# Last scores and memory products on quarters of the TensorE array, and a reordered first expert step

### What is the reference?

```python
# attention with a memory: B, H, S, D = 4, 8, 576, 64
scores = scale * np.matmul(q, k.transpose(0, 1, 3, 2))      # causal, softmax over keys
a = softmax(np.where(causal, -1e9, scores))
local = np.matmul(a, v)
q_p = phi(q)                                                # phi(x) = elu(x) + 1
mem_out = (q_p @ M_prev) / (q_p @ z_prev + 1e-6)            # M_prev: D x D per head
x = g * mem_out + (1 - g) * local                           # -> 2304 tokens x 512
# first expert layer, d_ff = 1024
h = x @ w_in
solu = h * softmax(h)
x = (layer_norm(solu) * g_ln) @ w_out
# second expert layer, d_ff = 1536
out = (sigmoid(x @ w_gate) * (x @ w_val)) @ w_out2
```

### What does the change do?

Three things. (1) The four matmuls of the tail tile ran on two quarters of the array (rows and columns 0 to 63 for head 0, 64 to 127 for head 1), two on each. Now the second half of the keys uses operands loaded a second time with the two heads' partitions exchanged (`turned`), so that the four matmuls use four different quarters. Four more transfers for each pair bring `turned`. (2) The memory's product used five pairs of records on the whole array with a block-diagonal operand. It becomes twenty 64 x 64 matmuls of 66 columns, each head writing a PSUM bank of its own, and `scale_memory` goes by heads, not by groups of tiles. `mz` comes in one transfer, not two. (3) In the step of the first expert tile (t = 0) the tail scores, their maximum and exponential move forward into the middle of the step, one transposed block moves from ScalarE to VectorE, and parts of the splitting of `w_out` are placed elsewhere; at t = 1 the transposes of the expert tile come after the weighting of v.

```diff
+    def act_fills(g):
+        if g < HP:
+            return list(range(NF))
+        return [0, 2, 5, 6] if g == HP else [0, 2, 4, 5, 6]
...
         def memory_part(g, n):
-            tiles = (MAIN, ST - MAIN)[n]
...
-            return o[:, 0:tiles * 2 * VC].rearrange("p (i h c) -> p i h c", i=tiles, h=2)
+            return o[:, 0:ST * VC].rearrange("p (i c) -> p i c", i=ST)
...
+            def load_turned(g):
+                for n in range(2):
+                    to, of = slice(n * D, n * D + D), slice((1 - n) * D, (1 - n) * D + D)
+                    sp.dma_start(turned[to, 0:REST],
+                                 q[bass.ds(g, 1), of, FULL * P:S].rearrange("o p s -> (o p) s")).then_inc(turned_in, 16)
+                    sp.dma_start(turned[to, REST:REST + HALF],
+                                 k[bass.ds(g, 1), of, HALF:S].rearrange("o p s -> (o p) s")).then_inc(turned_in, 16)
...
+                if 0 < g < PAIRS:
+                    sp.wait_ge(s_ready, NU * g)
+                    sp.wait_ge(turned_in, TURNED_IN * g)
+                    load_turned(g)
...
             sp.wait_ge(zeros, 1)
             load_mz(0)
+            load_turned(0)
             load_v(0)
... (ScalarE, step)
-                if t:
+                if t > 1:
                     moe_ln(t - 1)
                 keep_both(g - 2)
+                if t == 1:
+                    moe_ln(t - 1)
...
+                for f in W2_HI_TILE.get(g, ()):
+                    split_w2(f)
+                if t == 0:
+                    exp_tile(g, 8)
                 keep_pt(g - 1, 0)
                 keep_pt(g - 1, 2)
                 moe_exp(t)
-                keep_pt(g - 1, 4)
+                if 4 in act_fills(g - 1):
+                    keep_pt(g - 1, 4)
... (VectorE, step)
+                if t == 0:
+                    split_w2(W2_LO_TILE[g][0])
+                    unit_max(g, 6)
+                    split_w2(W2_LO_TILE[g][1])
                 keep_pt(g - 1, 1)
...
                 keep_pt(g - 1, 3)
+                if t == 0:
+                    keep_pt(g - 1, 4)
... (TensorE)
                     o = s_tile(g, TAIL_TILE)
-                    for a in range(2):
-                        for h in range(2):
-                            r = slice(h * D, h * D + D)
-                            last = mm(o[r, a, :], qkT[r, g % 2, 0, FULL * P:S], qkT[r, g % 2, 1, a * HALF:(a + 1) * HALF],
-                                      start=True, stop=True)
+                    for h in range(2):
+                        r = slice(h * D, h * D + D)
+                        mm(o[r, 0, :], qkT[r, g % 2, 0, FULL * P:S], qkT[r, g % 2, 1, 0:HALF],
+                           start=True, stop=True, skip_group_check=True)
+                    for h in range(2):
+                        r, other = slice(h * D, h * D + D), slice((1 - h) * D, (1 - h) * D + D)
+                        last = mm(o[r, 1, :], turned[other, 0:REST], turned[other, REST:REST + HALF],
+                                  start=True, stop=True, skip_group_check=True)
...
-                for n in range(2):
-                    o = memory_part(g, n)
-                    part = part_tiles(n)
-                    for i in range(part.start, part.stop):
-                        last = mm(o[:, i - part.start, :, :], phi[:, i * P:(i + 1) * P], mz[:, :, :], start=True, stop=True)
-                    last.then_inc(mem_ready, 1)
+                for i in range(ST):
+                    for c in range(2):
+                        to, a = slice(c * D, c * D + D), i * P + c * D
+                        for n in range(2):
+                            r = slice(n * D, n * D + D)
+                            last = mm(memory_part(g, n)[to, i, :], phi[r, a:a + D], mz[r, 0:VC], start=True, stop=True,
+                                      skip_group_check=True)
+                            if i == ST - 1 and c == 1:
+                                last.then_inc(mem_ready, 1)
... (TensorE, step)
+                if t > 1:
                     moe_transpose(t - 1)
+                elif t == 1:
+                    pe.wait_ge(u_ok, t)
                 weighted(g - 2)
+                if t == 1:
+                    moe_transpose(t - 1)
...
+                if t == 0:
+                    scores(g, 3)
                 moe_hidden(t, 12, 18)
...
-                if g < PAIRS:
+                if t and g < PAIRS:
                     scores(g, 3)
```

More of the change, by code:

```diff
@@ L39, in attn_moe_kernel @@
     VC = D + 2
-    MAIN = 3
     BOTH = 2
@@ L69, in attn_moe_kernel, with dve_fills @@
     PT_COLS = 512 * (NF - 1) + P * len(FILLS[-1])
[L70 to L75, removed]
+    def act_fills(g):
+        if g < HP:
+            return list(range(NF))
+        return [0, 2, 5, 6] if g == HP else [0, 2, 4, 5, 6]
+    def dve_fills(g):
+        return [n for n in range(NF) if n not in act_fills(g)]
     def act_copies(g):
-        return NF * min(g, ACT_PAIRS) + NA * max(g - ACT_PAIRS, 0)
+        return sum(len(act_fills(i)) for i in range(g))
     def dve_copies(g):
-        return ND * max(g - ACT_PAIRS, 0)
+        return sum(len(dve_fills(i)) for i in range(g))
     assert FULL == 4 and NB == 9 and NF == 7
@@ L123, in attn_moe_kernel @@
         v_raw = s1("v_raw", [P, ST, 2, D], F32)
-        mz = s1("mz", [P, 2, VC], F32)
+        mz = s1("mz", [P, D + 8], F32)
         qkT = s1("qkT", [P, 2, 2, S], F32)
+        turned = s1("turned", [P, REST + HALF], F32)
         qexp = s1("qexp", [P, S], F32)
@@ L129, in attn_moe_kernel @@
         memo = s1("memo", [P, ST, 2, D], F32)
-        nrm_w = s1("nrm_w", [P, ST, 2], F32)
-        c_mem = s1("c_mem", [P, ST, 2], F32)
+        nrm_w = s1("nrm_w", [P, 2, ST], F32)
+        c_mem = s1("c_mem", [P, 2, ST], F32)
         p_nat = [s1(f"p_nat{b}", [P, P_COLS], F32) for b in range(2)]
@@ L144, in attn_moe_kernel @@
         mask_tail = s1("mask_tail", [P, S], F32)
-        used = (ST * 2 * D + 2 * VC + 4 * S + 2 * S + ST * P + ST * 2 * D + 4 * ST + 2 * P_COLS + PT_COLS + 64 + PAIRS * NB
+        used = (ST * 2 * D + D + 8 + 4 * S + REST + HALF + 2 * S + ST * P + ST * 2 * D + 4 * ST + 2 * P_COLS + PT_COLS + 64 + PAIRS * NB
                 + H + 2 * H + 2 * HEADS + FULL * P + S)
@@ L230, in memory_part @@
                 o = t_bk[n]
-            return o[:, 0:tiles * 2 * VC].rearrange("p (i h c) -> p i h c", i=tiles, h=2)
-        def part_tiles(n):
-            return (slice(0, MAIN), slice(MAIN, ST))[n]
+            return o[:, 0:ST * VC].rearrange("p (i c) -> p i c", i=ST)
         def h_banks(even):
@@ L285, in attn_moe_kernel @@
         k_in = sem("k_in")
+        turned_in = sem("turned_in")
         v_in = sem("v_in")
@@ L369, in attn_moe_kernel @@
         V_IN = 16 * 2
-        MZ_IN = 16 * 2
+        MZ_IN = 16
+        TURNED_IN = 16 * 4
         def wait(eng, s, value):
@@ L396, in attn_moe_kernel @@
         W1_LO_MEM, W1_LO_PHI = {2: (1,), 3: (3,)}, {1: (0,), 2: (2,)}
-        W2_HI_MID, W2_HI_END = {4: (0, 1)}, {4: (2, 3, 4), 5: (5, 6, 7)}
+        W2_HI_MID, W2_HI_TILE, W2_HI_END = {4: (0, 1)}, {5: (5, 6)}, {4: (2, 3, 4), 5: (7,)}
         W2_LO_PHI, W2_LO_TILE = {4: (0, 1)}, {5: (2, 3, 4), 6: (5, 6, 7)}
@@ L425, in load_v @@
                 sp.dma_start(v_raw[0:REST, FULL, :, :].rearrange("p h d -> p (h d)"), rows[FULL * P:S, :]).then_inc(v_in, 16)
+            def load_turned(g):
[5 more added lines that the diff above has]
+                                 k[bass.ds(g, 1), of, HALF:S].rearrange("o p s -> (o p) s")).then_inc(turned_in, 16)
             def load_mz(g):
-                for n in range(2):
-                    sp.dma_start(mz[n * D:n * D + D, n, 0:D + 1],
-                                 mz_rows[bass.ds(g, 1), n * D:n * D + D, :].rearrange("o d e -> (o d) e")).then_inc(mz_in, 16)
+                sp.dma_start(mz[:, 0:D + 1], mz_rows[bass.ds(g, 1), :, :].rearrange("o d e -> (o d) e")).then_inc(mz_in, 16)
             def step(g):
@@ L776, in step @@
                 moe_exp(t)
-                keep_pt(g - 1, 4)
+                if 4 in act_fills(g - 1):
+                    keep_pt(g - 1, 4)
                 keep_pt(g - 1, 5)
+                if t == 0:
+                    keep_pt(g - 1, 6)
                 moe_square(t)
-                keep_pt(g - 1, 6)
-                if g < PAIRS:
+                if t:
+                    keep_pt(g - 1, 6)
+                if t and g < PAIRS:
                     exp_tile(g, 8)
@@ L841, in _ @@
             nc.vector.memset(half[:, :], -0.5)
-            nc.vector.memset(mz[:, :, :], 0.0).then_inc(zeros, 1)
+            nc.vector.memset(mz[:, :], 0.0).then_inc(zeros, 1)
             nc.vector.memset(phi[:, S:ST * P], 1.0)
@@ L902, in scale_memory @@
             def scale_memory(g, n):
-                part = part_tiles(n)
-                tiles = part.stop - part.start
                 o = memory_part(g, n)
                 dve.wait_ge(mem_ready, 2 * g + n + 1)
```

(38 more changed lines are left out.)

### What does the profiler show before the change?

One profiled execution on the slowest core, in us unless ns is written; L12 is line 12 of the kernel. 1 busy time (PEld: TensorE's weight loads), 2 busy tenths in 40 slices (PEclk: granted clock), 3 DMA queues, 4 the chain that ended last, 5 costly groups with the idle time before them and its releaser, 6 DMA issues.

```text
span 853.6 us, 14375 instructions
## 1 busy us (share of the span) xinstructions
PE 830.8 (97%) x5224; PEld 697.2 (82%) x5224; DVE 600.7 (70%) x1456; ACT 466.6 (55%) x966; POOL 39.0 (5%) x47
## 2 busy tenths in 40 slices
PE   5998999999999999999999999999999999999998
PEld 3565777777777777877889999999999999999997
DVE  7987877766667775578665777688677678666653
ACT  6987655665655553464443445565444456444443
POOL 1000000000000000121000000000000000000000
PEclk9999999999999999999999999999999999999999
DMA  6251111111110100100204211113111113111002
GB/s 200 72 171 40 35 45 45 44 44 31 43 44 22 40 17 15 50 0 2 74 26 130 93 36 40 50 50 124 50 50 34 41 51 116 58 50 50 26 0 75
DMA packets 62166, 46.56 MB, mean 55 GB/s; under 512 B 6544, under 2 KB 52624, under 8 KB 62096
## 3 DMA queue, kind: packets, MB, share of 16 engines
q1 hardware_dynamic: 62096, 45.64, 17.4%
HBM read 40.91 MB, written 4.72 MB: 53 GB/s over the span
## 4 chain that ended last, share of the span: by engine, by line
PE 92%; DVE 4%; issue 2%; ACT 2%; DMA 0%; POOL 0%; SPq 0%; DVEq 0%; ACTq 0%
PE tt_bk L1489 10%; PE tt_bk L1487 10%; PE tt_bk L1488 10%; PE m_bk L1366 9%; PE s_bk L1390 7%; PE s_bk L1245 4%; PE o_bk L1308 4%; PE tt_bk L1300 4%; PE o_bk L1390 4%; PE s_bk L1539 3%; PE s_bk L1540 3%; PE s_bk L1538 3%; PE m_bk L1539 2%; PE m_bk L1540 2%; PE s_bk L1366 2%
## 5 line engine op out<-in xcount | busy, mean ns | idle before, releaser
L1489 PE MATMUL tt_bk<-xc_hi,wc_lo 128*128 128x384 f32 x476 | 160.0, 336 | 0.0
L1487 PE MATMUL tt_bk<-xc_hi,wc_hi 128*128 128x384 f32 x476 | 159.9, 336 | 0.0
L1488 PE MATMUL tt_bk<-xc_lo,wc_hi 128*128 128x384 f32 x476 | 159.8, 336 | 0.0
L574 ACT ACTIVATE p_nat<-p_nat,negmax 128x512 f32<-128x512 f32 (+2 forms) x144 | 83.0, 578 | 62.8 <-DVE negmax L876 62.8
L1090 DVE TENSOR_TENSOR wc_lo<-wc_raw,wc_hi 128x768 fp32r<-128x768 f32 x72 | 78.3, 1088 | 31.9 <-ACT wc_hi L639 31.9
L1487 PEld LDWEIGHTS tt_bk<-xc_hi,wc_hi 128*128 128x128 f32 x476 | 89.4, 188 | 6.1
L1488 PEld LDWEIGHTS tt_bk<-xc_lo,wc_hi 128*128 128x128 f32 x476 | 89.4, 188 | 6.1
L1489 PEld LDWEIGHTS tt_bk<-xc_hi,wc_lo 128*128 128x128 f32 x476 | 89.4, 188 | 0.0
L876 DVE CUSTOM_DVE_ANT_0 p_nat<-s_bk,mask 128x384 f32<-128x384 f32 (+2 forms) x124 | 54.9, 489 | 22.9 <-PE s_bk L1245 22.5
L639 ACT CAST wc_hi<-wc_raw 128x768 fp32r<-128x768 f32 x72 | 64.5, 946 | 3.1 <-DVE wc_raw L1084 3.1
L581 ACT COPY pT<-tt_bk 128x512 f32<-128x512 f32 (+1 forms) x88 | 46.1, 552 | 31.5 <-PE tt_bk L1300 30.0
(11 more groups left out here) (211 smaller groups left out, 1796.8 us busy)
## 6 DMA issues: line engine op xcount, KB each, us to landing
wc_raw<-in_moe_w_val SPq DMA_DIRECT2D x36, 256.0 KB, 2.9
wc_raw<-in_moe_w_gate SPq DMA_DIRECT2D x36, 256.0 KB, 3.3
qkT<-in_q SPq DMA_DIRECT2D x16, 288.0 KB, 2.8
qkT<-in_k SPq DMA_DIRECT2D x16, 288.0 KB, 3.2
v_raw<-in_v SPq DMA_DIRECT2D x16, 256.0 KB, 2.7
out<-o_sb SPq DMA_DIRECT2D x15, 256.0 KB, 2.2
w_raw<-in_moe_w_out SPq DMA_DIRECT2D x12, 256.0 KB, 4.5
xT<-in_moe_w_in SPq DMA_DIRECT2D x1, 2048.0 KB, 8.7
```

Of the source, the lines that this page charges most:

```text
L574: nc.scalar.activation(p_tile(g, tile), p_tile(g, tile), ACT.Exp, bias=negmax[:, n:n + 1], scale=-1.0, accum_out=den[:, n:n + 1]).then_inc ...
L1487: mm(o, hi[:, k, c, :], xc_hi[:, j, c, :], start=start and c == 0, stop=False, skip_group_check=True)
L1488: mm(o, hi[:, k, c, :], xc_lo[:, j, c, :], start=False, stop=False, skip_group_check=True)
L1489: last = mm(o, lo[:, k, c, :], xc_hi[:, j, c, :], start=False, stop=c == 1, skip_group_check=True)
```

### How long did it take before?

| | |
|---|---|
| median of 3 runs | 855.62 us (855.41 to 857.23) |
| profiled execution | 855.62 us, span 853.6 us |
| PE (TensorE matmul) busy | 830.8 us, 97% |
| DVE (VectorE) busy | 600.7 us, 70% |
| ACT (ScalarE) busy | 466.6 us, 55% |
| chain that ended last | PE 92%, DVE 4%, issue 2%, ACT 2% |

### What was predicted before the run?

TensorE was taken to bound the kernel from about the second expert tile on. The terms -4.8 - 1.2 - 2.0 + 1.2 + 0.4 summed to -6.4 us, giving 849.2 us, range 845.0 to 853.0.

### What happened to the run time?

New time over old: 0.9908, so faster.

The changed kernel takes 848.21 us (median, 846.39 to 849.33) where the kernel before took 856.42 us in the same runs: a ratio of 0.9908, 95% interval 0.9897 to 0.992, 8.2 us less (7.9 by the ratio). The profiled execution of the changed kernel took 849.21 us, one of its longer ones.

A forecast was written before the change was run, and what follows sets the result against it.

The forecast's parts named there:

- The tail scores: Tail scores in the full steps: four quarters save about 0.48 us per pair, 4.8 us over ten pairs.
- The early pairs: Early pairs, which also wait for VectorE and ScalarE: half the tail scores' saving counted for five, 1.2 us.
- The memory's product: Forty small records at 34 ns take 1.36 us, at best 1.1; 0.1 us lost per pair, 1.2 us over twelve.
- The new order of the first expert steps: First expert tile's stretch and next step: moving tail scores forward into TensorE's idle time gives back about 2 us.
- The start: Loads at the start: four more transfers per pair delay the first loads, costing perhaps 0.4 us.
- The strongest way to the other side: Small memory matmuls do not overlap, 70 ns each, 2.8 us per pair: about 868 us; chance of slower 0.07.

### Why was the prediction right, and where its sum was not?

The forecast was 849.2 us, 845.0 to 853.0, faster. The measured time is 848.21 us, 0.8% faster than the kernel before (ratio 0.9908, 0.9897 to 0.992). The direction, the range and the bottleneck hold. The sum met the time by luck: wrong terms cancelled, above all a loss where the memory's product gained and a gain where the new order cost.

The main cause of the gain is that TensorE, which bounds the kernel from the second expert tile on, does its two small products on all four quarters of the array. With these two products alone, in the old order of the steps, the kernel took 846.84 us against 855.6 (ratio 0.9892, 0.9879 to 0.9905). Each full step fell from 24.19 to 23.21 us, which is 7.9 us over the eight steps from pair 7 to pair 15, and 1.4 us more behind that start.

Point by point:

- **The tail scores: right.** The forecast was 0.48 us for each full step, by the rate of the scores that already used four quarters. The group fell from 1.12 to 0.64 us; with the tail scores alone changed, a full step is 0.46 us shorter and the kernel took 852.64 us. The rate itself gives 0.57 us for 288 columns, and the forecast put 0.6 to 0.65 without saying why. An estimate from the rows fits: 0.11 us of the 1.02 belong to the work on the whole array that follows, and (1.02 - 0.11) x 288/512 + 0.11 is 0.62 us.
- **The early pairs: wrong.** Half of the gain was counted for five of them, 1.2 us. Nothing came: in the changed kernel pair 5 starts 0.2 us earlier than before, and those 0.2 us are there by pair 2; from pair 2 to pair 5 it is 39.8 us in both. TensorE's shorter work became waiting for ScalarE's copies of the turned probabilities (5.1 us of such waits before, 7.9 us after, in the first 352 us).
- **The memory's product: wrong in size and sign.** The step that failed is the one that took the fastest 64-column records in view, 34 ns each, as a floor for the new ones. Those records are 128 rows high and 64 columns wide, so at most two run side by side: in the trace two start within 7 ns and the next two 58 ns after them. The new ones are 64 x 64 and go round all four quarters, four starting together every 58 ns. So the 34 ns were the price of a record with two side by side, and with four it halves. Forty took 0.70 us, 17.5 ns each, and with the scores in front shorter by 0.11 us the saving is 0.5 us a step, not a loss of 0.1. Changed alone, the product gave 4.5 us (851.1 us; 5.2 us by the ratio). Turned so that only two quarters can run side by side, the same forty records took 1.09 us, 27 ns each, and the kernel 3.6 us more (850.44 for 846.84). Over ten to eleven steps the term is a gain of about 5 to 5.5 us; the forecast had a loss of 1.2 us.
- **The new order of the first expert steps: wrong in sign.** It was to give 2 us back. Alone it made the kernel slower, 858.99 us, ratio 1.0031 (1.0018 to 1.0043). On top of the two products it cost 1.4 us in the medians (848.21 for 846.84), which the intervals of the ratios don't separate. The forecast looked at the idle time in the stretch and not at what released the work behind it. The step of tile 0 did end 1.9 us earlier. But the step after it hangs on a chain over ScalarE, GpSimd and VectorE to the normalized rows of tile 0, and these were ready at 88.1 us, not at 86.5: moving the tail scores into the first layer's product pushed that product's end back by about 0.6 us, and VectorE's normalization took 1.80 us for 0.81. The split of these rows ended 1.6 us later as well. And with v weighted ahead of the transposes of these rows, only 2.1 us of TensorE's work were left to cover the split, for 5.5 before, so TensorE reached the memory's product at 90.3 us and waited 3.1 us. Then TensorE ran at half the clock for 6 us. With nine matmuls that need nothing of this moved into that wait, the kernel took 845.16 us and the clock stayed at 2.4 GHz in that stretch.
- **The start: too small, and not the whole story.** 0.4 us were set down for four more transfers ahead of the loads of pair 1. With the tail scores alone changed pair 2 started 1.1 us late, since behind a wait of 2.4 us for q the clock fell. In the profiled execution of the changed kernel pair 2 started 0.2 us early all the same, although it waited 1.5 us for q and the clock was down for a while there too.
- **The strongest way to the other side**, small matmuls that don't overlap (868 us), did not come: the four quarters ran side by side.

So the terms were about -4.1 to -4.6 (tail scores, nine to ten steps), 0, -5 to -5.5, +1.4 to +2.7 and 0 to +1, together -5.4 to -8.7 us, where the forecast had -4.8, -1.2, +1.2, -2 and +0.4. By the ratios the three parts measured alone add up to a gain of about 6 us (3.5 and 5.2 gained, 2.7 lost) and the change as a whole gives 7.9; each of these figures is good to about 1.1 us, so the difference is not clear of the noise. Part of the scatter is the clock, which falls in one execution at the start and in another at tile 1: the changed kernel's own runs lie between 846.39 us with a mean clock of 0.998 and 849.33 us with 0.994.

### What carries over to other kernels?

Small matmuls that use a quarter of the array are to be priced by how many quarters run side by side in the order in which they are issued, and a rate read from other records is to be carried over per tile of the array: 34 ns with two tiles side by side were 17.5 ns with four. Idle time in a stretch is no gain in waiting: before work is moved into it, follow the chain that releases the next step, and fill a wait with work that no engine on that chain depends on. Measure each part of a change alone; here one part alone cost 2.7 us (by the ratio) where the other two together gave 9.2, and moving nine matmuls made the whole 3.0 us faster.

### What did the runs show of the hardware that was not expected?

Twenty fp32 64 x 64 matmuls of 66 columns, forty records, take 0.70 us when they go round the four quarters and 1.09 us when the same matmuls alternate between two. The two heads write different banks in both orders. The Trainium skill, TensorEngine Tiling (Array Packing), Gotcha 1: PSUM Pressure, says that tiles of different rows cannot access one PSUM bank at the same time. The tail scores show otherwise where the two tiles also differ in their columns, and so in the partitions that they write. In both kernels the two heads' quarters write the same bank; their records start 6 ns apart (at 226.20 us before, at 225.03 after), and the next record on the same quarter starts 0.24 to 0.29 us later. The eight records took 1.12 us before, where at 0.24 us each, one after the other, they would have taken 1.9. No run here puts tiles of different rows and the same columns into one bank.

The clock fell to half behind waits of TensorE, and where it fell differed between kernels whose waits were alike. With q late, 2.7 us of waiting at 9 to 12 us were followed by 0.50 from 14 to 17 us in the kernel with both products and the old order. With pair 1's loads put first in that kernel the clock was up at the start, TensorE busy 5.36 of the 11 us from 10 to 21 us, and it was down from 84 to 90 us, where the kernel that differs only in the loads kept 1.00 with TensorE busy 3.60 of 6 us. So an edit's gain at one place can be given back at another that it doesn't touch: the kernel took 846.84 us either way.

VectorE's normalization of 128 x 1024 elements took 1.80 us in the changed kernel and 0.81 us before. In the changed kernel GpSimd's subtraction runs in the same microseconds:

```profile
86.27 1.28 POOL L546 TENSOR_TENSOR x_lo<-xT,x_hi 128x512 fp32r<-128x512 f32 x1 [0.38 <-ACT x_hi L616]
86.30 1.80 DVE L996 TENSOR_SCALAR u_moe<-u_moe,st 128x1024 f32<-128x1024 f32 x1
```

In the kernel before, the same subtraction runs from 88.02 us, beside four of VectorE's scalings of 128 x 384 elements and less, which took 2.19 us there and 1.14 us elsewhere. Which engine loses depends on which starts first. In nine later steps of the kernel before VectorE starts first; then its normalization keeps its 0.81 us, and GpSimd's subtraction takes 1.56 us instead of 1.28:

```profile
132.65 0.81 DVE L974 TENSOR_SCALAR u_moe<-u_moe,st 128x1024 f32<-128x1024 f32 x1
...
133.04 1.56 POOL L532 TENSOR_TENSOR x_lo<-xT,x_hi 128x512 fp32r<-128x512 f32 x1 [0.79 <-ACT x_hi L602]
```

In one step (at 347 us) GpSimd starts first, and the normalization takes 1.58 us. In the changed kernel's step of tile 1 GpSimd was ahead by 0.03 us. That the two engines hold each other up is read from these overlaps; no run took the subtraction away.
